# The first down projection by seven block products, with h loaded and split whole

## The diff under test

The first down projection is computed with seven block products. The blocks are: two halves of the 1024 rows of wf, two halves of its 512 columns, and two halves of the 768 tokens of a batch. GpSimd makes the four combinations of h in the output buffer of up1, which grows from four blocks to seven, and one store writes all seven. The combinations of wf are made by VectorE during the last batch of up1. A step of the down projection takes one of the seven combinations of h, 128 x 1536, loads it into one of two buffers, splits it whole into one of three pairs of split buffers, and uses it for two output quads, with 2 x 4 x 3 matmuls; there are 28 steps. The results are put together in x2_set as in the other two stages. The sums of the weights of up2 (m) move from VectorE to GpSimd, and the last four of its nine pieces are split during up2. Buffers of SBUF and banks of PSUM are placed anew. In the diff, cut to its core:

```diff
@@ -53,6 +53,12 @@
...
 
+def products_done_down():
+
+    return {(2 * b + mp, n): 2 * (PRODUCTS * b + n) + mp + 1
+            for b in range(BATCH) for n in range(PRODUCTS) for mp in range(2)}
...
@@ -139,11 +147,11 @@
...
         x_dram = nc.dram_tensor("x_scratch", (2, P, KD, SEQ), F32, kind="Internal").ap()
-        h_dram = nc.dram_tensor("h_scratch", (BATCH, P, 2, K1, HALF), F32, kind="Internal").ap()
...
@@ -187,41 +199,41 @@
...
-        h_set = [tile(f"h_set{i}", R + a, [2, 2, HALF]) for i, a in enumerate((52224, 91136))]
...
-        wf_raw = [tile(f"wf_raw{i}", R + 78848 + 4096 * i, [2 * D]) for i in range(3)]
-        wf_hi = tile("wf_hi", 0, [K1, D], F32R)
-        wf_lo = tile("wf_lo", 57344, [K1, D], F32R)
-        h_raw = [tile(f"h_raw{i}", 16384 + 3072 * i, [2, HALF]) for i in range(4)]
-        hh_at = [73728, 79872, 29184]
-        hh_hi = [tile(f"hh_hi{i}", a, [2, HALF], F32R) for i, a in enumerate(hh_at)]
-        hh_lo = [tile(f"hh_lo{i}", a + 3072, [2, HALF], F32R) for i, a in enumerate(hh_at)]
-        x2_out = tile("x2_out", R + 78848, [KD, HALF])
...
+        h_set = [tile(f"h_set{i}", R + a, [PRODUCTS, HALF]) for i, a in enumerate((52224, 91136))]
...
+        wf_raw = [tile(f"wf_raw{i}", R + a, [FF1]) for i, a in enumerate((78848, 82944, 87040, 0))]
+        wf_sum = [tile(f"wf_sum{i}", R + a, [FF1]) for i, a in enumerate((4096, 106496))]
+        wf_hi = tile("wf_hi", 0, [PRODUCTS, K1 // 2, 2, P], F32R)
+        wf_lo = tile("wf_lo", 57344, [PRODUCTS, K1 // 2, 2, P], F32R)
+        h_raw = [tile(f"h_raw{i}", R + 15360 + 6144 * i, [4, HALF]) for i in range(2)]
+        hh_at = [28672, 86016, 40960]
+        hh_hi = [tile(f"hh_hi{i}", a, [4, HALF], F32R) for i, a in enumerate(hh_at)]
+        hh_lo = [tile(f"hh_lo{i}", a + 6144, [4, HALF], F32R) for i, a in enumerate(hh_at)]
+        x2_set = [tile(f"x2_set{i}", R + a, [4, HALF]) for i, a in enumerate((78848, 84992))]
...
@@ -314,23 +331,38 @@
...
+
+        M_EARLY, M_FROM, M_STEPS, M_LATE_STEPS = 5, 3, 2, 4
+
+        WF_ORDER = (0, 2, 1, 3, 4, 5, 6)
+        WF_STEPS = {1: (0,), 2: (1, 2, 3), 3: (4,), 4: (5, 6, 7), 5: (8, 9), 6: (10,)}
...
-            if g % 4 == 3:
-                engine.wait_ge(x2_done, KD * (g // 4 + 1))
-            else:
...
+        def wf_item(n):
+
+            return (wf_raw[0], wf_sum[1], wf_sum[0], wf_raw[2], wf_raw[1], wf_raw[3], wf_sum[0])[n][:, :]
+
+        def m_steps(w):
...
+            first = M_STEPS * (w - M_FROM)
+            return [(8 + k // PRODUCTS, k % PRODUCTS) for k in range(max(first, 0), first + M_STEPS)
+                    if k < M_EARLY * PRODUCTS]
+
+        def m_late_steps(q):
...
@@ -446,18 +474,32 @@
...
+            def store_h(pair):
+                sp.wait_ge(up1.c11_joined, pair + 1)
+                sp.wait_ge(h_sums, 4 * (pair + 1))
+                sp.dma_start(h_dram[pair // 4, :, :, pair % 4, :], h_set[pair % 2][:, :, :])\
+                    .then_inc(up1.stored[pair % 2], 16)
+
+            def store_x2(q):
+                sp.wait_ge(down1.c11_copied, q + 1)
+                sp.wait_ge(down1.c22_done, q + 1)
+                sp.wait_ge(down1.c21_done, q + 1)
+                sp.wait_ge(down1.c12_done, q + 1)
+                sp.dma_start(x2_dram[q // 2, :, q % 2::2, :],
+                             x2_set[q % 2][:, :, :].rearrange("p (h t) i -> p h (t i)", h=2))\
+                    .then_inc(down1.stored[q % 2], 16)
...
@@ -471,78 +513,86 @@
...
             def load_h(g):
-                b = g // 8
-                if g % 8 == 0:
+                b, n = g // PRODUCTS, g % PRODUCTS
+                if n == 0:
                     for i in range(2):
-                        sp.wait_ge(up1.stored[i], 32 * 2 * (b + 1))
-                if g >= 4:
-                    sp.wait_ge(hh_split, g - 3)
-                c = g % 4
-                sp.dma_start(h_raw[g % 4][:, :, :], h_dram[b, :, (g // 4) % 2, 2 * c:2 * c + 2, :])\
-                    .then_inc(h_loaded[g % 4], 16)
+                        sp.wait_ge(up1.stored[i], 16 * 2 * (b + 1))
+                if g >= 2:
+                    sp.wait_ge(hh_split, g - 1)
+                sp.dma_start(h_raw[g % 2][:, :, :], h_dram[b, :, n]).then_inc(h_loaded[g % 2], 16)
...
+            sp.wait_ge(up1.product, up1.done[8 * 3 - 1, 6])
+            for g in range(2):
                 load_h(g)
-            store_results(up1, 14, h_dram)
-            store_results(up1, 15, h_dram)
+            for pair in range(12, 15):
+                store_h(pair)
+            for g in range(2, 4):
+                load_h(g)
+            store_h(15)
...
-            def store_x2(hf):
-                sp.wait_ge(x2_copied, KD * (hf + 1))
-                t = hf % 2
-                sp.dma_start(x2_dram[hf // 2, :, :, HALF * t:HALF * (t + 1)], x2_out[:, :, :])\
-                    .then_inc(x2_stored, 16)
...
+            for w in range(28):
+                b, n = w // PRODUCTS, w % PRODUCTS
+                if n == 0 and b > 0:
+                    store_x2(2 * b - 1)
+                if w + 4 < 28:
+                    load_h(w + 4)
+                if w == 1:
                     load_m(8)
                     load_m(9)
...
+                if w in (8, 12, 15):
+                    load_m({8: 10, 12: 11, 15: 12}[w])
+                if n == 6 and b < 3:
+                    store_x2(2 * b)
+                if w == 16:
...
+                    load_m(13)
+            store_x2(6)
             store_x2(7)
 
...
@@ -590,6 +640,46 @@
...
+            def less(dst, a, b):
+                return nc.gpsimd.tensor_tensor(dst, a, b, ALU.subtract)
+
+            for pair in range(16):
+
+                x = h_set[pair % 2]
+                pool.wait_ge(up1.c11_joined, pair + 1)
+                pool.wait_ge(up1.joined, 3 * (pair + 1))
+                less(x[:, 4], x[:, 6], x[:, 2]).then_inc(h_sums, 1)
+                pool.wait_ge(h_sums, 4 * pair + 1)
+                less(x[:, 2], x[:, 2], x[:, 0]).then_inc(h_sums, 1)
+                pool.wait_ge(h_sums, 4 * pair + 2)
+                less(x[:, 1], x[:, 6], x[:, 2]).then_inc(h_sums, 1)
+                pool.wait_ge(h_sums, 4 * pair + 3)
+                less(x[:, 5], x[:, 3], x[:, 1]).then_inc(h_sums, 1)
...
+            for p in range(8, 17):
+                made = 4 * (p - 8)
+                pool.wait_ge(piece_loaded[p], 16)
+                if p in (8, 9):
+                    pool.wait_ge(up1.product, up1.done[up1.total - 1, 6])
...
+                    pool.wait_ge(piece_split, PRODUCTS * (p if p == 13 else p - 1))
+                total, second, third = piece_sum[p]
+                nc.gpsimd.tensor_tensor(total[:, :], piece_raw[p][:, 1], piece_raw[p][:, 3], ALU.add)\
+                    .then_inc(m_sums, 1)
+                pool.wait_ge(m_sums, made + 1)
+                less(second[:, :], total[:, :], piece_raw[p][:, 0]).then_inc(m_sums, 1)
+                less(third[:, :], piece_raw[p][:, 0], piece_raw[p][:, 1]).then_inc(m_sums, 1)
+                pool.wait_ge(m_sums, made + 2)
+                pool.wait_ge(piece_split, PRODUCTS * p + 4)
+                less(total[:, :], piece_raw[p][:, 2], second[:, :]).then_inc(m_sums, 1)
...
@@ -743,44 +839,57 @@
...
-                        x2_part(0, 0, 0)
-                        x2_part(0, 0, 1)
+                        x2_product(0, 0, 0)
+                        x2_product(0, 0, 1)
...
-            def x2_part(hf, c, mt):
...
-                g = 4 * hf + c
...
+            def x2_product(b, n, mp):
+
+                q = 2 * b + mp
...
+                else:
+                    if n == 0:
+                        pe.wait_ge(down1.c11_copied, q - 1)
+                    if n == 1:
+                        pe.wait_ge(down1.c21_done, q - 1)
+                    if n == 2:
+                        pe.wait_ge(down1.c12_done, q - 1)
+                if n == 3:
+                    pe.wait_ge(down1.s1_done, q + 1)
+                if n == 4:
+                    pe.wait_ge(down1.t_done, q + 1)
+                if n == 5:
+                    pe.wait_ge(down1.v_done, q + 1)
+                if n == 6:
+                    pe.wait_ge(down1.c22_done, q + 1)
+                g = PRODUCTS * b + n
+                if mp == 0:
                     pe.wait_ge(hh_split, g + 1)
-                if c == 0 and hf == 0:
-                    if mt == 0:
-                        pe.wait_ge(wf_split, 4)
-                    if mt == 2:
-                        pe.wait_ge(up1.c11_copied, 16)
-                        pe.wait_ge(up1.c21_done, 31)
-                if c == 0 and hf == 1 and mt == 0:
-                    pe.wait_ge(up1.c11_joined, 16)
-                    pe.wait_ge(up1.c21_done, 32)
-                    pe.wait_ge(up1.c12_done, 32)
-                if c == 0 and hf >= 2:
-                    pe.wait_ge(x2_copied, KD * (hf - 2) + mt + 1)
-                cols = slice(mt * P, (mt + 1) * P)
-                for j in range(2):
```

(221 more changed lines are left out.)

262 lines of the change are left out of this document (131 added, 131 removed).

## What the kernel has to compute

```python
def _moe_ref(x, w1, w2, w3, w_out):          # x: 3072 tokens x 512
    a = x @ w1                               # 512 x 1024
    b = x @ w2                               # 512 x 1024
    h = a * b @ w3                           # 1024 x 1024
    return (h @ w_out).astype(np.float32)    # 1024 x 512

def _moe2_ref(x, w1, w2, w3, w_out):
    h = np.maximum(np.maximum(x @ w1, x @ w2), x @ w3)   # 512 x 768, three times
    return (h @ w_out).astype(np.float32)                # 768 x 512

def reference(**kwargs):
    attn_out = _attn_ref(**attn_kwargs)      # decayed linear attention, 4 x 8 heads x 768 x 64
    x = attn_out.transpose(0, 2, 1, 3).reshape(3072, 512)
    x = _moe_ref(x=x, **moe_kwargs)
    return _moe2_ref(x=x, **moe2_kwargs)
```

## Baseline

| what | before |
| --- | --- |
| time, median of three runs | 859.25 us |
| the profiled execution: its time, its span | 860.28 us, 858.5 us |
| TensorE busy in the span | 843.1 us (98%), 5656 matmuls |
| VectorE, ScalarE, GpSimd busy | 517.0 us (60%), 259.8 us (30%), 36.2 us (4%) |
| chain that ended last, by engine | PE 93%, DMA 2%, DVE 2% |
| TensorE busy in each fortieth of the span | nine tenths or more in all but three slices, the first, the sixth and the last |
| granted clock of TensorE | 0.998 of full speed |
| HBM read and written | 75.24 MB, 39.85 MB |

### Profiler output for the unedited kernel

How to read it: one execution, slowest core, us unless ns; L and a number is a source line. 1 busy time by engine, 2 the same in 40 slices (tenths; PEclk the granted TensorE clock), 3 DMA queues, 4 the chain that set the end, 5 groups by cost and what they waited for, 6 DMA issues and landing times.

```text
span 858.5 us, 13885 instructions
## 1 busy us (share of the span) xinstructions
PE 843.1 (98%) x5656; PEld 810.4 (94%) x5656; DVE 517.0 (60%) x929; ACT 259.8 (30%) x512; POOL 36.2 (4%) x34
## 2 busy tenths in 40 slices
PE   7999979999999999999999999999999999999998
PEld 5889969999999999999999999999999999988886
DVE  4869756884675666636664545775775676652220
ACT  4556452230121312135653410210220121223331
POOL 0035430000000000000000000000000000000000
PEclk9999999999999999999999999999999999999999
DMA  9649982113131134176656221131121131444531
GB/s 365 283 169 358 355 314 98 37 66 119 73 111 60 52 119 163 38 235 212 203 178 187 89 111 38 37 111 38 37 111 38 37 111 38 147 131 171 171 127 63
DMA packets 47646, 115.97 MB, mean 135 GB/s; under 512 B 3808, under 2 KB 28384, under 8 KB 45536
## 3 DMA queue, kind: packets, MB, share of 16 engines
q1 hardware_dynamic: 47584, 115.10, 38.0%
HBM read 75.24 MB, written 39.85 MB: 134 GB/s over the span
## 4 chain that ended last, share of the span: by engine, by line
PE 93%; DMA 2%; DVE 2%; SPq 1%; issue 1%; ACT 0%; DVEq 0%
PE bank L597 29%; PE bank L599 29%; PE bank L598 29%; PE bank L667 2%; PE bank L631 2%; DMA v_sb<-qkv 1%; DVE xs_lo L1057 1%; PE bank L652 1%; PE bank L685 1%; DMA k_sb<-qkv 1%; SPq L392 1%; DVE h_set L1168 0%; SPq L432 0%; DVE temp L1168 0%; DMA fold_raw<-fold 0%
## 5 line engine op out<-in xcount | busy, mean ns | idle before, releaser
L597 PE MATMUL bank<-xs_hi,m_hi 128*128 128x384 f32 x504 | 168.6, 335 | 0.9 <-DVE h_set L1168 0.9
L599 PE MATMUL bank<-xs_hi,m_lo 128*128 128x384 f32 x504 | 168.4, 334 | 0.0
L598 PE MATMUL bank<-xs_lo,m_hi 128*128 128x384 f32 x504 | 168.4, 334 | 0.0
L597 PE MATMUL bank<-xs_hi,w_hi 128*128 128x384 f32 x448 | 149.9, 335 | 0.0
L599 PE MATMUL bank<-xs_hi,w_lo 128*128 128x384 f32 x448 | 149.6, 334 | 0.0
L598 PE MATMUL bank<-xs_lo,w_hi 128*128 128x384 f32 x448 | 149.6, 334 | 0.0
L1168 DVE TENSOR_TENSOR temp<-temp,bank 128x384 f32<-128x384 f32 x152 | 83.5, 553 | 70.5 <-PE bank L599 70.4
L1168 DVE TENSOR_TENSOR h_set<-h_set,bank 128x384 f32<-128x384 f32 x140 | 77.5, 553 | 64.1 <-PE bank L599 63.2
L597 PEld LDWEIGHTS bank<-xs_hi,m_hi 128*128 128x128 f32 x504 | 94.6, 188 | 1.9 <-DVE xs_lo L1057 1.7
L598 PEld LDWEIGHTS bank<-xs_lo,m_hi 128*128 128x128 f32 x504 | 94.6, 188 | 0.0
L599 PEld LDWEIGHTS bank<-xs_hi,m_lo 128*128 128x128 f32 x504 | 94.6, 188 | 0.0
(11 more groups left out here) (84 smaller groups left out, 1190.5 us busy)
## 6 DMA issues: line engine op xcount, KB each, us to landing
h_scratch<-h_set SPq DMA_DIRECT2D x56, 384.0 KB, 3.0
h_raw<-h_scratch SPq DMA_DIRECT2D x32, 384.0 KB, 3.7
h_raw<-h_scratch SPq DMA_DIRECT2D x8, 1152.0 KB, 6.3
k_sb<-qkv SPq DMA_DIRECT2D x12, 512.0 KB, 6.2
q_sb<-qkv SPq DMA_DIRECT2D x12, 512.0 KB, 7.0
v_sb<-qkv SPq DMA_DIRECT2D x12, 512.0 KB, 6.1
x_scratch<-x_out SPq DMA_DIRECT2D x8, 768.0 KB, 5.3
x_raw<-x_scratch SPq DMA_DIRECT2D x4, 1536.0 KB, 7.6
```

What stands on the lines that cost most here:

```text
L597: nc.tensor.matmul(dst, w_hi, v_hi, start=first, stop=False, skip_group_check=True)
L598: nc.tensor.matmul(dst, w_hi, v_lo, start=False, stop=False, skip_group_check=True)
L599: return nc.tensor.matmul(dst, w_lo, v_hi, start=False, stop=last, skip_group_check=True)
```

## A guess before measuring

TensorE was taken as the limit, busy for 98% of the span, with its feed the doubtful part: 859.25 - 16.6 for 96 fewer matmuls + 6.5 of stalls = 849 us, range 842.5 to 857.

## Measured

Run time went up by 1.2%.

The kernel after the change takes 869.05 us (median; 868.27 to 871.93), the kernel before, on the same chips, 860.25 us (857.99 to 861.55): the ratio is 1.0116 with a 95% interval of 1.0092 to 1.014. It is slower by about 1.2%, where 849 us were forecast.

A forecast was written before the change was run, and what follows sets the result against it.

The forecast's parts named there:

- The worth of the matmuls, 16.6 us: Down projection, TensorE: 672 matmuls on h instead of 768, 96 x 173 ns = 16.6 us off the path if TensorE stays fed.
- The stalls, 6.5 us: Down projection: all TensorE waits for h, from the feed falling behind, queueing and a late start, taken as 6.5 us.
- 0.15 us in each of 28 steps: Down projection: the feed of h through two load buffers falls behind by 0.15 us a step, with queueing on top.
- The start, a load "some 4 us late": Start of down projection: step 4's load, issued behind the last store of h, which waits for GpSimd, may come 4 us late.
- four at about 1 us: up1: four dependent GpSimd subtractions, up to about 1 us each, from 1.06 us for 512 columns.
- 5.0 us were counted: Down projection: a 768 KB load of h takes 5.0 us, halfway between the rows of 384 and 1152 KB.
- Two load buffers: Down projection: load, rounding and subtraction of one buffer take 8.6 us but must fit into two steps, 8.3 us.
- VectorE, "room enough": VectorE gains about 40 combinations and gives the sums of m to GpSimd; claimed to be room enough.
- The way named for a slower kernel: up1: subtractions and a 1344 KB store free buffers 1.3 us late per pair; sixteen pairs lose 20 us, 863 us; slower 0.08.

## Looking back

### Why the prediction was wrong

The gain was sized right as far as the runs show, the losses were not. The forecast was 859.25 us less 16.6 us for 96 matmuls, plus 6.5 us of stalls, 849 us; measured were 869.05 us against 860.25. The main cause is that TensorE stood idle for its feed, above all because of GpSimd's four combinations per output set of up1: they are late at the seam between up1 and the down projection, and they stretch VectorE's work. With these subtractions cut to 8 of 384 columns and nothing else changed, the kernel took 861.38 us, 7.7 us less. The down projection took 134.7 us where its 648 matmuls need 112.4, and up1 lost 6.0 us.

With the loads of steps 4 and 5 ahead of the last store of h, ScalarE's first copies of a batch behind its next rounding, and a third load buffer for h, the kernel took 855.05 us; with GpSimd's subtractions cut as well it took 842.79 us, another 12.3 us less, against 859.17 us for the kernel before. The last of these leaves out most of three of the seven combinations of h, so it shows what the waits cost and is no kernel to use. Its 16.4 us of gain come near the 16.6 us of the forecast partly by luck: 3.6 us of them are an earlier start of up1, which is not the work of the 96 matmuls. up1 and the down projection together got 13.2 us shorter, and TensorE still waited for 3.5 us in them.

- **The worth of the matmuls, 16.6 us: right as far as shown.** TensorE was the limit, and a matmul of 128 x 384 cost 173 ns before. With all four edits, 13.2 us come back in the two stages and 3.5 us of waits are left there, 16.7 us in sum.
- **The stalls, 6.5 us: the term that failed.** They were 22.3 us in the down projection and 6.0 us in up1, for which the sum had nothing. Three waits, each in part hidden behind another, make up the first, and the prediction named two of them. Its own terms, 0.15 us in each of 28 steps and some 4 us at the start, would have given about 8 us; it took 6.5.
- **The start, a load "some 4 us late": right in kind, too small.** The load of h for step 4 stood behind the last store of h and so behind GpSimd's last subtractions. These took 7.1 us from first to last, where four at about 1 us were counted: two took 2.46 and 2.42 us while VectorE subtracted, the other two 1.01 and 1.02 us. The load then took 7.8 us, where 5.0 us were counted. TensorE stood still for 8.3 us and ran at half clock until 391 us. With the loads of steps 4 and 5 ahead of the store, the kernel took 864.16 us, 4.9 us less; part of the wait came back later, at the next limit, and with it half clock.
- **Two load buffers: right in kind, not by the sum, and not the first to bind.** For a load, a rounding and a subtraction in one buffer 8.6 us were forecast against 8.3 us for two steps. Measured were 4.4 + 1.49 + 1.76 = 7.7 us by the medians, which would fit, while TensorE was slowed by other waits. With the start and ScalarE's order mended, a round of 10.3 us with a load of 6.9 us stood in the chain: the slow single loads break the round, not the median. A third buffer took the kernel from 859.01 to 855.05 us, and with it went all waits of TensorE after the first steps.
- **What was not seen: ScalarE's program order.** The two output buffers of a batch of the down projection (x2_set) must be stored before the next batch may copy into them, and ScalarE's rounding of h stood behind that copy. The store landed 6.6 us after its issue. Moving the copies behind the next rounding, with no transfer changed, took the kernel to 864.49 us, 4.6 us less. The prediction had looked at what stands behind a waiting instruction on SyncE, at the start, but not on ScalarE; that is the step to mend.
- **VectorE, "room enough": wrong in up1.** The prediction counted neither how full VectorE is in up1 nor that GpSimd would slow it. While GpSimd subtracted, a subtraction of 128 x 768 with both operands in SBUF took 1.77 us instead of 0.95. That was in the first batch of up1, where VectorE was busy for 26.75 of 30 us (154 to 184 us), and TensorE waited for it twice, 1.25 and 1.48 us. With GpSimd's subtractions cut to 8 columns up1 took 238.7 instead of 243.2 us.
- **The way named for a slower kernel, output buffers of up1 not free in time (863 us, a sum without the 6.5 us of stalls): not what happened.** ScalarE did wait 67.8 us in all for those stores, all of it between 185 and 350 us, but there TensorE shows no wait at all. The outcome lay on that side for other reasons.

What stays open: up1 starts 3.7 us earlier in the profile of the changed kernel (123.4 against 127.1 us), and about as early in all the variants. In the kernel before, TensorE waited there for a load of v (us in total, times, longest):

```profile
PE bank L667 <- DMA v_sb<-qkv: 2.5, 1, 2.5
```

It then ran at half clock from 124 to 127 us. The changed kernel shows neither. The change issues the store of the folded weights one round of attention later; whether that is the reason was not tested. Of the 6.0 us lost in up1, 1.5 us are left with GpSimd's subtractions cut, and they were not followed up.

### What to carry to other kernels

When work is taken off the busiest engine, count each helper's queue in program order: what waits ahead of the instruction that feeds the busy engine is part of the feed, even if it has nothing to do with it. Limits in series hide each other, so a single repair may give back only half of what the wait that it removes costs (4.9 of about 10 us here) and its worth shows only with the next one gone. Work moved to GpSimd isn't free because GpSimd is idle: look at whether VectorE works on two SBUF operands at the same time, and at whether a transfer waits for its result at a seam between stages.

### What the runs showed of the hardware

- VectorE and GpSimd slow each other. Groups of VectorE in up1 (count, busy us, mean ns, idle before), in the changed kernel:

```profile
L1295 DVE TENSOR_TENSOR temp<-temp,bank 128x384 f32<-128x384 f32 x74 | 40.1, 549 | 27.9 <-PE bank L689 26.9 <-ACT temp L927 0.8
L1177 DVE TENSOR_TENSOR xs_lo<-x,xs_hi 128x768 fp32r<-128x768 f32 x12 | 13.6, 1155 | 0.0
...
L1192 DVE TENSOR_TENSOR piece_sum<-piece_raw 128x256 f32<-128x256 f32 x2 | 1.7, 827 | 0.0
```

  With GpSimd's subtractions cut to 8 columns the three means are 552, 954 and 422 ns. Operations with both operands in SBUF are stretched where GpSimd works at the same time; the one that reads a bank of PSUM is not. The Trainium skill, "SBUF — State Buffer", section Who interferes with whom, states that a VectorE instruction with two SBUF inputs contends with a GpSimd instruction that reads SBUF, that one with at most one SBUF input doesn't (outside VectorE's 2-port modes), and that the contention is an exclusive lock. The trace agrees: 1.77 - 0.95 = 0.82 us more for one operation of VectorE, less than the 1.01 us of one GpSimd subtraction, and on the other side 2.46 - 1.01 = 1.45 us more for a GpSimd subtraction beside VectorE's subtractions of h, less than the 1.76 us of one of these.
- A GpSimd subtraction of 128 x 384 took 1.01 us at best, and one of 128 x 8 still 0.39 us on average, so a large part of it does not depend on the number of columns.
- After a hole of 8.3 us TensorE came back at half its clock, and ten matmuls took 3.0 us where at 173 ns they take 1.7; so a hole can cost more than its length. A hole of 2.07 us did the same in the kernel with the loads first (at 444 us), and did not in the changed kernel (at 449 us).
